# Second values panel split in one go, one tanh moved past a chunk boundary, the softmax guard on ScalarE for the first twelve steps

### What does this kernel compute?

```python
# q, k, v: 4 batches x 8 heads x 576 x 64
scores = np.where(mask, scores + bias[None], -1000000000.0)   # window of 128 keys
scores = scores - np.max(scores, axis=-1, keepdims=True)
attn = np.exp(scores)
attn = attn / (np.sum(attn, axis=-1, keepdims=True) + 1e-09)
x = attn @ v                                                  # 4 x 576 x 512

h = np.maximum(x @ w_in, 0.0)                                 # 512 -> 1024
h = h * sigmoid(conv3(h, conv_w)) ;  x = h @ w_out            # 1024 -> 512

gate = sigmoid(causal_conv5(x, conv_w2))
y = (gate * (x @ w_val)) @ w_out2                             # 512 -> 512
```

### What was edited?

Three things are done. GpSimd makes all four low pieces of the values' second panel at beat 1 of chunk 1, ahead of chunk 1's first `g1_low`, and no longer one by one between the `g1_low` of beats 2 to 5. ScalarE's last tanh of chunk 0's second gate, `gate2_rows(0, 3)`, goes from the last beat of chunk 0 to beat 8 of chunk 1. In the first 12 steps ScalarE adds 1e-9 to its own row sums, after a wait for its own exp, and VectorE only takes the reciprocal.

```diff
-                if c == 1 and 2 <= j < 2 + PANEL // PIECE:
-                    val_low(P_VAL + 1, PIECE * (j - 2))
+                if c == 1 and j == 1:
+
+                    for at in range(0, PANEL, PIECE):
+                        val_low(P_VAL + 1, at)
...
                 last.then_inc(probs_done, 1)
+                if step < FIRST:
+                    n = len(halves_of(t))
+                    act.wait_ge(probs_done, step + 1)
+                    act.activation(guarded[r][:, 0:n], total[r][:, 0:n], ACT.Copy,
+                                   bias=1e-9).then_inc(total_guarded, 1)
...
+                if c == 1 and j == KW:
+                    gate2_rows(0, KM - 1)
                 if c < CHUNKS and 1 <= j < KW + 1:
                     gate_rows(c, j - 1)
...
                 if c < CHUNKS and j >= OUT0 + 2:
                     gate2_rows(c, 2 * (j - OUT0) - KM)
-                    gate2_rows(c, 2 * (j - OUT0) - KM + 1)
+                    if c > 0 or j < BEATS - 1:
+
+                        gate2_rows(c, 2 * (j - OUT0) - KM + 1)
...
                 r, n = step % RING, len(halves_of(where(step)[1]))
+                if step < FIRST:
+
+                    return
                 dve.wait_ge(probs_done, step + 1)
                 dve.tensor_scalar(guarded[r][:, 0:n], total[r][:, 0:n], 1e-9, None,
                                   ALU.add).then_inc(total_guarded, 1)
```

### Where does the old version spend its time?

One profiled execution on the slowest core, in us unless ns is written; L12 is line 12 of the kernel. 1 busy time (PEld: TensorE's weight loads), 2 busy tenths in 40 slices (PEclk: granted clock), 3 DMA queues, 4 the chain that ended last, 5 costly groups with the idle time before them and its releaser, 6 DMA issues.

```text
span 433.2 us, 10214 instructions
## 1 busy us (share of the span) xinstructions
PE 418.6 (97%) x3680; PEld 384.8 (89%) x3680; DVE 317.1 (73%) x1109; ACT 275.7 (64%) x885; POOL 86.6 (20%) x121
## 2 busy tenths in 40 slices
PE   7879999699999999999999999999999999999997
PEld 5557689698899989998889988998889999999997
DVE  5978969768966788288994788378894778457750
ACT  3867883957668754587767854487666954276132
POOL 2142659620002300050000500032000320023000
PEclk9999999979999999999999999999999999999999
DMA  8873220002112002300223002120211000000002
GB/s 296 313 264 92 73 76 2 0 2 73 42 53 75 2 6 72 127 2 2 76 64 101 2 3 74 58 71 2 75 50 67 2 2 2 28 29 2 0 17 94
DMA packets 24274, 25.84 MB, mean 60 GB/s; under 512 B 6048, under 2 KB 18336, under 8 KB 24224
## 3 DMA queue, kind: packets, MB, share of 16 engines
q1 hardware_dynamic: 23696, 24.93, 17.8%
q10 hardware_dynamic: 528, 0.26, 0.2%
HBM read 20.47 MB, written 4.72 MB: 58 GB/s over the span
## 4 chain that ended last, share of the span: by engine, by line
PE 78%; DVE 13%; ACT 5%; issue 2%; DMA 1%; DVEq 0%; ACTq 0%
PE bank L1019 20%; PE bank L1020 20%; PE bank L1021 20%; PE bank L993 6%; PE bank L946 5%; PE bank L962 5%; PE bank L1072 2%; DVE gate L864 2%; DVE conv L806 2%; ACT conv L593 1%; DVE wide_all L712 1%; DVE probs_all L712 1%; DVE wide_all L744 1%; ACT bank L584 1%; DMA k_all<-k_t 1%
## 5 line engine op out<-in xcount | busy, mean ns | idle before, releaser
L1019 PE MATMUL bank<-g_hi,w_hi 128*128 128x288 f32 x384 | 115.9, 302 | 0.0
L1020 PE MATMUL bank<-g_lo,w_hi 128*128 128x288 f32 x384 | 113.3, 295 | 0.0
L1021 PE MATMUL bank<-g_hi,w_lo 128*128 128x288 f32 x384 | 113.1, 295 | 0.0
L475 POOL TENSOR_TENSOR g_lo<-conv,g_hi 128x288 fp32r<-128x288 f32 x64 | 52.9, 828 | 287.6 <-ACT g_hi L606 287.5
L1019 PE MATMUL bank<-x_hi,w_hi 128*128 128x290 f32 (+1 forms) x352 | 105.2, 299 | 3.5 <-issue 3.5
L806 DVE SCALAR_TENSOR_TENSOR conv<-bank,taps,conv 128x288 f32<-128x288 f32 (+1 forms) x128 | 65.6, 514 | 55.7 <-ACT conv L593 55.4
L1020 PE MATMUL bank<-x_lo,w_hi 128*128 128x290 f32 (+1 forms) x352 | 105.2, 299 | 0.0
L1021 PE MATMUL bank<-x_hi,w_lo 128*128 128x290 f32 (+1 forms) x352 | 104.8, 298 | 0.0
L1019 PEld LDWEIGHTS bank<-g_hi,w_hi 128*128 128x128 f32 x384 | 72.2, 188 | 0.2 <-POOL g_lo L475 0.2
L1020 PEld LDWEIGHTS bank<-g_lo,w_hi 128*128 128x128 f32 x384 | 72.3, 188 | 0.0
L1021 PEld LDWEIGHTS bank<-g_hi,w_lo 128*128 128x128 f32 x384 | 72.2, 188 | 0.0
(11 more groups left out here) (63 smaller groups left out, 592.4 us busy)
## 6 DMA issues: line engine op xcount, KB each, us to landing
w_raw<-panels SPq DMA_DIRECT2D x12, 512.0 KB, 6.3
y_t<-y_sb SPq DMA_DIRECT2D x32, 144.0 KB, 1.7
q_tile<-q_t SPq DMA_DIRECT2D x16, 256.0 KB, 3.1
v_tile<-v_tiles SPq DMA_DIRECT2D x16, 256.0 KB, 2.8
k_all<-k_t SPq DMA_DIRECT2D x15, 256.0 KB, 3.8
q_tile<-q_t SPq DMA_DIRECT2D x4, 128.0 KB, 2.9
k_all<-k_t SPq DMA_DIRECT2D x4, 128.0 KB, 3.0
v_tile<-v_tiles SPq DMA_DIRECT2D x4, 128.0 KB, 2.6
```

What stands on the lines that cost most here:

```text
L475: pool.tensor_tensor(g1_lo[:, m, :], conv[n % DEPTH][:, :], g1_hi[:, m, :], ALU.subtract).then_inc(g1_lo_done, 1)
L1019: pe.matmul(out, w_hi[:, p, col:col + P], hi(k), start=start, stop=False)
L1020: pe.matmul(out, w_hi[:, p, col:col + P], lo(k), start=False, stop=False)
L1021: last = pe.matmul(out, w_lo[:, p, col:col + P], hi(k), start=False, stop=stop)
```

### What were the times without the change?

| | before |
|---|---|
| time, median of 3 | 433.66 us (433.41 to 434.07) |
| profiled execution, its own time | 435.01 us |
| its span in the profile | 433.2 us |
| PE busy | 418.6 us (97%) |
| DVE busy | 317.1 us (73%) |
| ACT busy | 275.7 us (64%) |
| POOL busy | 86.6 us (20%) |

### What was predicted before the run?

TensorE, 97% busy, was taken to set the end. Gains of 1.3 + 1.3 + 2.6 = 5.2 us, less some 0.4, with the lone run even, gave 428.9 us, between 427.4 and 431.4.

### Did it help?

New time over old: 0.9893, so faster.

The changed kernel takes 429.62 us (median of 5, 428.83 to 429.95) against 434.07 us for the kernel before beside it (median of 5, 433.41 to 434.22): ratio 0.9893, 95% interval 0.9873 to 0.9912, or 4.45 us less. A later comparison on one chip gave 429.54 against 434.10 us (ratio 0.9899, 0.9875 to 0.9924). The profiled execution took 429.62 us, with a span of 427.8 us; the profiled span before was 433.2.

What follows compares the result with a forecast made beforehand.

Steps and rivals of the forecast that it cites:

- GpSimd's last low weight piece: Hole before chunk 1's values: pieces made in one go end near 80 us, leaving only the gated row; gain 1.3 us.
- the early tanh of ScalarE: Start of chunk 1: moving it removes VectorE's 1.34 us idle time; gated row ends near 83.9, hole about 0.7 us.
- The clock would stay up: First two value products, 24 matmuls behind the hole: the shorter hole leaves the granted clock up, saving about 2.6 us.
- 0.4 us lost: After the hole: VectorE reaches the next slot later than TensorE, taking some 0.4 us off the gain.
- The lone run even: First 12 steps: VectorE saves about 0.2 us per step, ScalarE takes on 0.3; even, within 0.8 us either way.
- My price for ScalarE: First 12 steps: ScalarE takes on an estimated 0.3 us per step, wait for its own exp included.

### Why was the prediction right, and where its terms were off?

The main cause of the 4.45 us is the hand-over to the value products during chunk 1. TensorE idled 3.45 us ahead of them and idles 0.67 now, and the granted clock stays at its upper level (1.00, 2.4 GHz) where it had been at 0.52, near the lower one (1.2 GHz), for the next two products. With the softmax guard put back on VectorE and the rest of the change kept, the kernel takes 430.64 us against 433.89 before, so this part alone is worth 3.25 us. The rest, 1.0 us, is the lone run, the 12 attention steps ahead of everything else. The forecast was 428.9 us, from 427.4 to 431.4, or 4.8 us less than the 433.66 known then; 429.62 us lies inside, but the terms erred both ways.

- *GpSimd's last low weight piece held the values up by 1.3 us, the early tanh of ScalarE by 1.3 more.* Right. Both were needed, since TensorE waits for the later of two conditions, the last piece and VectorE's gated row (ScalarE, held up in that tanh until VectorE's last tap was done, came 4 us later to the first ReLU of chunk 1, 76.28 against 72.25 us, and VectorE idled 1.34 us for it): with the weight pieces made one by one again the hole is 2.00 us and the kernel takes 431.10 us; with the tanh back at the end of chunk 0 it is 2.09 us and 431.69. With both moved the gated row ends at 82.69, TensorE has run out of work at 82.08, and the hole is 0.67 us; about 0.7 was forecast.
- *The clock would stay up over the first two value products, worth 2.6 us.* The mechanism was right: 5.93 us became 3.39, and with the hole of the kernel before filled by useless products, nothing else changed, the clock stayed at 1.00 and the stretch took 3.35 us. The 2.6 us does not follow from the figures beside it, since 24 matmuls at 0.24 instead of 0.125 us make 2.8; the starts of the full-clock matmuls lie 0.133 us apart, which gives 2.6, and the two traces differ by 2.54. What was mis-sized is how often it counts: it was the size of one trace. The 28 executions of the kernel before have mean clocks of 0.992, 0.996 or 1.0 and take 434.66, 433.57 and 432.64 us on average; the profiled one was of the first kind. On average the kept clock is worth some 1.3 us. The clock was down for 6.8 us in that profiled execution, and for 3.4 us in the traces of the two variants with holes of 2.00 and 2.09 us, whose mean clocks were 0.996 and 0.995. By these lengths I estimate that the executions of the kernel before at 0.996 had about 3.5 us at half clock and those at 1.0 next to none; none of them was traced. The Trainium skill, "TensorE: Matmul & The Clock Gate", section "Part 1: The HAM clock gate", calls the number of slow matmuls at a kernel's start run-variable and warns against fitting to a specific count. These executions agree in that the loss varies from run to run (mean clocks of 0.992 to 1.0), but here behind a hole in mid-kernel.
- *0.4 us lost because VectorE reaches the next attention slot later than TensorE.* Right that a late VectorE takes some of the gain back, but undersized, and not by the direct way: TensorE's lead over the kernel before falls from 6.40 to 5.26 us in the slot at beat 12 of chunk 1, 1.1 us lost. It waits 1.09 us there for a copy of ScalarE that stands behind two roundings, which wait for VectorE's gated rows (those start at 91.18 and 91.91, behind VectorE's softmax slot). I had looked at VectorE's own dues to TensorE and not at what ScalarE, in order, would hold behind them. With the copy put ahead of the second rounding the wait is 0.35 us and the kernel takes 428.97 us against 429.54.
- *The lone run even, within 0.8 us, because ScalarE with the guard becomes as tight as VectorE was.* Wrong: it gains 1.24 us in the trace and 1.0 in the median time (430.64 us with the guard back on VectorE). My price for ScalarE, 0.3 us a step, was near: the activation is 0.20 us, and with the wait for its own exp the step grows by about 0.25. What failed is the step from price to slot. Where both engines do full steps, ScalarE with the guard has a slot (two steps) of about 3.2 us against VectorE's 3.4 to 3.8 before, so handing work over still shortened them; I called the two equally tight without adding them up. The slot from 24 us on gains by VectorE's saving alone, since ScalarE has by then gone on to steps without a guard.

The rows of ScalarE in the changed kernel that show the price (exp, its sum read out, guard, next copy):

```profile
18.30 0.44 ACT L514 ACTIVATE wide_all<-wide_all,neg_max 128x192 f32<-128x192 f32 x1
18.64 0.19 ACT L514 ACTIVATION_READ_ACCUMULATOR wide_all<-wide_all,neg_max 128x1 f32 x1
18.86 0.20 ACT L521 ACTIVATE guarded<-total 128x2 f32<-128x2 f32 x1
18.97 0.57 ACT L547 COPY probs_t<-bank 128x512 f32<-128x512 f32 x1
```

Without a guard the copy starts 0.10 us after the sum is read out (18.26 and 18.36 in the kernel before); here it is 0.33, so 0.23 more. VectorE now and then waits for the guard:

```profile
15.91 0.17 DVE L746 RECIPROCAL inverse<-guarded 128x2 f32<-128x2 f32 x1 [0.24 <-ACT guarded L521]
```

So the hand-over was foreseen, and that the total came so close is in part luck: the lone run's unforeseen 1.0 us made up for half of what the clock (about 1.3 less) and beat 12 (0.7 more lost) took away. With these corrections the forecast's 4.8 us become 3.8; of the remaining 0.65 to the measured 4.45, some 0.4 is that the kernel before took 434.07 us beside it and not 433.66, and 0.2 that the hole shrank by 2.78 us and not 2.6.

### What carries over to other kernels?

Where the bounding engine has one long wait, list every condition of that wait with its end time: the gain of moving one stops at the next, and here two had to move to close a hole of 3.45 us. A term for the clock taken from a single trace should be weighed by how often executions show that clock. After a hole is closed, look at the next meeting points of all engines, those that stand behind another in an in-order queue too, for the slack that the hole had given them.

### What did the runs show of the hardware that was not expected?

The same kernel met different clocks from execution to execution. Only one execution of each kernel was traced, or two, so the lengths of hole below are those of the traces, and whether they vary in the other executions is not shown. With a hole of 2.00 us the mean granted clock of the execution was 0.996 in four of six executions and 0.999 or 1.0 in two, and the time differed by 1.5 us between them; with 2.09 us it was 0.995 or 0.996 in all four; with 3.45 us it was 0.992, 0.996 and 1.0 in 12, 12 and 4 of 28. With 0.67 us it was 0.999 or 1.0 in ten of eleven, and with 0.65 us, in the two other kernels that kept the short hole, in all twelve. What decides between them within one kernel no trace here shows.

The clock did not fall in step with the hole. TensorE ran out of work at 83.17, 82.29 and 81.68 us in the three traces with long holes, and the granted clock went from 1.00 to 0.50 2.4, 2.7 and 2.3 us later. For the hole of 3.45 us that was inside it, for those of 2.00 and 2.09 us 0.7 and 0.2 us behind its end, with TensorE at work again. It was back at 1.00 after 6.8, 3.4 and 3.4 us.

One pair of `normalise` in the kernel before took 0.90 us (at 28.94 us) where the same pair takes 0.55 in the changed kernel, in the one with the guard put back and in the one with its hole filled. So a part of the 1.24 us by which the two traces differ in the lone run, up to 0.35 us, may be chance of one execution. The starts of the first product scatter by 0.4 to 0.5 us among traces with the guard on the same engine.
